# Leaving out the zero state and the unused last state of a chunked scan, adding a residual by transposes, and moving the routing chains

### What does this kernel compute?

```python
# attention, per batch and head (8 heads of 48 features)
for t in range(768):
    state = alpha[t][:, None] * state + outer(k[t], v[t])   # state starts at 0
    y[t] = q[t] @ state
# mixer: x is (2, 768, 384)
u = x + transpose(relu(transpose(x) @ w_tok1) @ w_tok2)
x = u + relu(u @ w_ch1) @ w_ch2
# experts
logits = x @ w_gate                                    # 8 experts
local  = sigmoid(x @ w_local)
e[s]   = argmax(logits[s]) if s == 0 or local[s] < 0.5 else e[s - 1]
out[s] = softmax(logits[s])[e[s]] * (relu(x[s] @ w1[e[s]]) @ w2[e[s]])
```

### What does the change do?

Six things change. The first chunk of a batch makes no product with the zero state. The last chunk of a batch turns no keys, makes no addition to the state and no copies of either; the semaphore counts follow (`carries`, `carried`). The residual comes from a whole copy of the attention's output (`x_whole`) that is added by three transposes per group, behind the token mix's products; ScalarE writes the copy in batch 0, and VectorE adds high and low part for it in batch 1. The first two `U` groups of a batch are interleaved, and in batch 0 the splits of the first channel weights are spread among the later groups. The sticky routing of the first two parts moves out of the token mix of batch 1 and from one place of the channel mix to others, with the expert weights' splits put in other places as well. The very last scatter is waited for behind the tests for overflow tiles.

```diff
...
         if k - 3 in WT_AT:
             steps += [("WT", piece) for piece in WT_AT[k - 3]]
     g, u = token(0)
-    steps += g + [("W", 0)] + weight2(0) + u
+    steps += [("W", 0)] + g + u[:2]
+    for x, y in zip(weight2(0), u[2:]):
+        steps += [y, x]
+    steps += u[2 + FB:]
     mix = sum(channel(0), [])
     attn = [("C", NC)]
     for n in range(NC + 1, NU):
...
     l0, l1, l2 = logits(0), logits(1), logits(2)
     v0, v1, v2, v3 = (rows(ch) for ch in range(NCH))
     steps += [("W", NB), g[0], l0[0], g[1]] + weight2(NB) + l0[1:]
-    steps += [u[0], v0[0], u[1], v0[1]] + turned(0) + [u[2], v0[2]] + u[3:5] + [("M", 0)] + u[5:]
+    steps += [u[0], u[1], v0[0], v0[1], u[2], v0[2]] + u[3:]
 
     def behind(block, n, *extra):
         groups = [y for y in block if y[0] in ("S1", "S2")]
         at = block.index(groups[n]) + 1
         block[at:at] = extra
 
-    behind(c0, 0, l1[0])
-    behind(c0, 1, l1[1])
-    behind(c0, 2, *l1[2:])
-    behind(c0, 5, *turned(1))
-    behind(c0, 6, v1[0])
-    behind(c0, 7, v1[1])
-    behind(c0, 8, v1[2], ("M", 1))
     pieces = [("E", e, c) for e in range(EARLY) for c in range(N_SPLIT)]
-    for n in range(N_SPLIT):
-        behind(c1, n, pieces.pop(0))
+    for x, after in ((c0, (0, 1, 9, 11)), (c1, (0, 1, 4, 6, 7, 9, 10, 11))):
+        for n in after:
+            behind(x, n, pieces.pop(0))
+    behind(c0, 2, *turned(0))
+    behind(c0, 5, ("M", 0))
+    behind(c0, 6, l1[0])
+    behind(c0, 7, l1[1])
+    behind(c0, 8, *l1[2:])
+    behind(c0, 11, v1[0])
+    behind(c1, 0, v1[1])
+    behind(c1, 1, v1[2])
+    behind(c1, 2, *turned(1))
+    behind(c1, 5, ("M", 1))
     steps += c0 + c1
 
     def part(j, ch):
...
     for f in range(FB):
         behind(a, FB + f, ("W2", w, f))
     behind(c, 0, *l2)
-    behind(c, 1, v2[0], *turned(2))
-    behind(c, 2, v2[1])
-    behind(c, 3, ("M", 2))
+    behind(c, 1, v2[0], ("TS", 2), ("TC", 2))
+    behind(c, 2, v2[1], ("T", 2))
     behind(c, 4, v2[2])
+    behind(c, 5, ("M", 2))
     behind(z, 2, *pieces)
     steps += a + b + c + z
 
...
         wc1_at = at[0]
         wc1 = [halves(f"wc1_{i}", KD, FB * P) for i in range(2)]
         wc2 = [halves(f"wc2_{i}", FB, D) for i in range(2)]
+        x_whole = nc.alloc_sbuf_tensor_at("x_whole", [P, NC * D], F32, offset=base + 4 * at[0])[:, :]
+        x_whole = x_whole.rearrange("p (k n) -> p k n", k=NC)
+        assert NC * D == 2 * FB * TW
         hc = halves("hc", FB, TW)
-        identr = take("identr", P, F32R)
         vt_flat = take("vt", KD * NTOK)
         vt = vt_flat.rearrange("p (k t) -> p k t", k=KD)
         wt_raw = vt_flat[:, 0:NC * DT + KT * S]
...
         y2_ok, yrow_ok = sem("y2_ok"), sem("yrow_ok")
         meta_ok = sem("meta_ok")
         scattered = sem("scattered")
+
+        def carries(n):
+
+            return n % NC < NC - 1
+
+        def carried(n):
+
+            return n - n // NC
 
         def wait_drained(eng, n):
             who, count = drained[n]
...
                     if n == NU - 1:
                         pool.wait_ge(pads_out, 16 * 2 * E)
                     if n % NC:
-                        pool.wait_ge(state_ok, 2 * n)
+                        pool.wait_ge(state_ok, 2 * carried(n))
                         pool.wait_ge(later_ok, n + 1)
                         pool.wait_ge(y_ok, n)
                         g.tensor_tensor(faded.rearrange("p (n e) -> p n e", n=NP),
...
                     else:
                         if n:
                             pool.wait_ge(y_ok, n)
-                            pool.wait_ge(state_ok, 2 * n)
+                            pool.wait_ge(state_ok, 2 * carried(n))
                         g.memset(faded, 0.0).then_inc(faded_ok, 1)
                 if s[0] == "M":
                     ch = s[1]
...
                     j = q % 2 * 2 + h
                     g.tensor_copy(dest[:, j:j + 1], xg[q % 2][h][:, D + 1:D + 2]).then_inc(meta_ok, 1)
 
-            def scatter(q, h):
+            def scatter(q, h, landed=True):
                 j = q % 2 * 2 + h
                 pool.wait_ge(meta_ok, 2 * q + h + 1)
                 pool.wait_ge(yrow_ok, 2 * q + h + 1)
                 g.indirect_dma_start(out_rows, bass.IndirectOffsetOnAxis(ap=dest[:, j:j + 1].bitcast(U32), axis=0),
                                      y_out[h], None, bounds_check=NTOK - 1, oob_is_err=False).then_inc(scattered, 16)
-                pool.wait_ge(scattered, (2 * q + h + 1) * 16)
+                if landed:
+                    pool.wait_ge(scattered, (2 * q + h + 1) * 16)
 
             meta(0)
             meta(1)
             for q in range(E):
                 scatter(q, 0)
-                scatter(q, 1)
+                scatter(q, 1, landed=q < E - 1)
                 if q + 2 < E:
                     meta(q + 2)
                 if q == E - 3:
...
             with ExitStack() as used:
                 for o in range(N_OVER):
                     used.enter_context(pool.If(owners[o] < E))
+                    if o == 0:
+                        pool.wait_ge(scattered, 2 * E * 16)
                     meta(E + o)
                     scatter(E + o, 0)
                     scatter(E + o, 1)
+            pool.wait_ge(scattered, 2 * E * 16)
 
 
         @block.scalar
...
                     if n >= 2:
                         act.wait_ge(kn_ok, n - 1)
                     a.copy(flat_steps(aflat[n % 2]), pairs(bank[0][:, :])).then_inc(a_flat, 1)
-                elif kind == "B":
+                elif kind == "B" and carries(s[1]):
                     n = s[1]
-                    act.wait_ge(knT, n + 1)
+                    act.wait_ge(knT, carried(n + 1))
                     if n >= 2:
-                        act.wait_ge(u_ok, n - 1)
+                        act.wait_ge(u_ok, carried(n - 1))
                     src = bank[5] if n < NC else bank[0]
                     a.copy(kt[n % 2], src[:, :]).then_inc(kt_ok, 1)
                 elif kind == "C":
...
                     if n == NC:
                         act.wait_ge(mix_ready, number[("U", 0, CPB - 1, KD - 1)] + 1)
                     src = bank[7] if n < NC else bank[2]
+                    if b == 0:
+                        a.copy(x_whole[:, c, :], src[:, 0:D])
                     a.copy(xt[0][:, c, :], src[:, 0:D]).then_inc(x_hi, 1)
                 elif kind == "WT":
                     hi, _, whole = wt_piece(s[1])
...
                     for j in range(2):
                         d.tensor_tensor(pairs(ms[n % 2][j]), pairs(bank[3 + j][:, :]),
                                         causal.unsqueeze(1).broadcast_to([P, NP, P]), ALU.mult).then_inc(ms_ok, 1)
-                elif kind == "C":
+                elif kind == "C" and carries(s[1]):
                     n = s[1]
-                    dve.wait_ge(u_ok, n + 1)
+                    dve.wait_ge(u_ok, carried(n + 1))
                     dve.wait_ge(faded_ok, n + 1)
                     ub = bank[6] if n < NC else bank[1]
                     for j in range(2):
...
                                     ALU.subtract).then_inc(x_ok, 1)
                 elif kind in ("G", "U", "S1"):
                     g = number[s]
+                    if kind == "G" and s[1] and s[2] == 0:
+                        for c in range(NC):
+                            d.tensor_tensor(x_whole[:, c, :], xt[0][:, c, :].bitcast(F32), xt[1][:, c, :].bitcast(F32),
+                                            ALU.add).then_inc(whole_ok, 1)
                     his[0] += 1
                     dve.wait_ge(mix_hi, his[0])
                     src = group_bank(g)[:, 0:TW]
...
                     n = s[1]
                     pe.wait_ge(kn_ok, n + 1)
                     kb_bank = bank[5] if n < NC else bank[0]
-                    if n < NC:
-                        if n:
-                            pe.wait_ge(kt_ok, n)
-                    else:
-                        pe.wait_ge(a_flat, n + 1)
-                    for p in range(NP):
-                        last = tr(kb_bank[:, p * P:(p + 1) * P], kn[n % 2][:, p * P:(p + 1) * P], ident[:])
-                    last.then_inc(knT, 1)
+                    if carries(n):
+                        if n < NC:
+                            if n:
+                                pe.wait_ge(kt_ok, carried(n))
+                        else:
+                            pe.wait_ge(a_flat, n + 1)
+                        for p in range(NP):
+                            last = tr(kb_bank[:, p * P:(p + 1) * P], kn[n % 2][:, p * P:(p + 1) * P], ident[:])
+                        last.then_inc(knT, 1)
                     pe.wait_ge(qn_ok, n + 1)
                     if n:
                         pe.wait_ge(ms_ok, 2 * n)
...
                     n = s[1]
                     vv = vb[n % 3]
                     pe.wait_ge(in_v[n % 3], 16 * (n // 3 + 1))
-                    pe.wait_ge(kt_ok, n + 1)
-                    if n < NC:
-                        if n:
```

(68 more changed lines are left out.)

### Where does the old version spend its time?

How to read it: one execution, slowest core, us unless ns; L and a number is a source line. 1 busy time by engine, 2 the same in 40 slices (tenths; PEclk the granted TensorE clock), 3 DMA queues, 4 the chain that set the end, 5 groups by cost and what they waited for, 6 DMA issues and landing times.

```text
span 458.0 us, 7580 instructions
## 1 busy us (share of the span) xinstructions
PE 435.7 (95%) x2980; PEld 419.8 (92%) x2980; DVE 271.5 (59%) x529; ACT 164.0 (36%) x323; POOL 75.1 (16%) x96
## 2 busy tenths in 40 slices
PE   4999899999999999999999998999999999999993
PEld 3998889999999989989899997988899999999993
DVE  6878743647548263273659785466366585585620
ACT  2223253232323211152437532235165374474420
POOL 3014130020303000202222200203101112202101
PEclk9999999999999999999999999999999999999998
DMA  9999404934352202951050200243678677541001
GB/s 147 209 229 188 75 18 137 278 53 125 49 136 24 100 2 69 396 190 53 1 155 2 103 1 1 81 144 94 203 262 259 228 244 270 175 165 62 17 15 36
DMA packets 76136, 57.23 MB, mean 125 GB/s; under 512 B 52402, under 2 KB 71630, under 8 KB 76096
## 3 DMA queue, kind: packets, MB, share of 16 engines
q1 hardware_dynamic: 72864, 49.98, 41.6%
q0 software_dynamic: 1792, 4.73, 2.8%
q10 hardware_dynamic: 1440, 1.98, 1.3%
HBM read 48.79 MB, written 8.68 MB: 125 GB/s over the span
## 4 chain that ended last, share of the span: by engine, by line
PE 83%; DVE 7%; DMA 3%; issue 2%; ACT 1%; POOL 1%; SPq 1%; ACTq 0%; DVEq 0%; POOLq 0%
PE bank L1223 22%; PE bank L1225 21%; PE bank L1224 21%; PE bank L1369 4%; PE bank L1338 3%; PE bank L1318 3%; PE bank L1365 2%; PE bank L1354 2%; PE bank L1456 2%; DMA xg<-sorted_rows 1%; DMA qb<-in_q 1%; PE bank L1413 1%; PE bank L1237 1%; PE bank L1330 1%; DVE route_sb L1124 1%
## 5 line engine op out<-in xcount | busy, mean ns | idle before, releaser
L978 DVE TENSOR_TENSOR expert_lo<-expert_raw,expert_hi 128x512 fp32r<-128x512 f32 x96 | 63.6, 699 | 1.6 <-ACT expert_hi L901 1.6
L1077 DVE SCALAR_TENSOR_TENSOR hc_lo<-bank,hc_hi 128x384 fp32r<-128x384 f32 x48 | 26.6, 555 | 44.3 <-ACT hc_hi L855 44.2
L1223 PE MATMUL bank<-hc_hi,wc_hi 128*128 128x384 f32 x144 | 49.7, 345 | 2.1 <-DVE hc_lo L1077 2.1
L855 ACT ACTIVATE hc_hi<-bank 128x384 fp32r<-128x384 f32 x48 | 23.6, 492 | 77.7 <-PE bank L1225 77.4
L1223 PE MATMUL bank<-ut_hi,wc_hi 128*128 128x384 f32 x144 | 49.8, 346 | 1.0 <-DVE vt L1086 1.0
L1225 PE MATMUL bank<-hc_hi,wc_lo 128*128 128x384 f32 x144 | 48.8, 339 | 0.0
L1224 PE MATMUL bank<-hc_lo,wc_hi 128*128 128x384 f32 x144 | 48.7, 338 | 0.0
L1225 PE MATMUL bank<-ut_hi,wc_lo 128*128 128x384 f32 x144 | 48.3, 336 | 0.0
L1224 PE MATMUL bank<-ut_lo,wc_hi 128*128 128x384 f32 x144 | 48.2, 335 | 0.0
L1086 DVE TENSOR_TENSOR vt<-bank,vt 128x384 f32<-128x384 f32 x48 | 26.1, 553 | 30.2 <-PE bank L1225 30.0
L1223 PE MATMUL bank<-expert_hi,hT_hi 128*128 128x384 f32 x128 | 43.8, 342 | 0.2 <-DVE hT_lo L1049 0.2
(11 more groups left out here) (178 smaller groups left out, 989.8 us busy)
## 6 DMA issues: line engine op xcount, KB each, us to landing
expert_raw<-in_moe_w SPq DMA_DIRECT2D x16, 1536.0 KB, 7.1
route_sb<-in_moe_w_ch SPq DMA_DIRECT2D x10, 576.0 KB, 5.2
raw_late<-in_moe_w_ch SPq DMA_DIRECT2D x6, 576.0 KB, 4.7
sorted_rows<-yrow SPq DMA_DIRECT2D x16, 193.0 KB, 4.1
ab<-in_alpha SPq DMA_DIRECT2D x12, 192.0 KB, 5.2
kb<-in_k SPq DMA_DIRECT2D x12, 192.0 KB, 5.1
qb<-in_q SPq DMA_DIRECT2D x12, 192.0 KB, 5.0
vb<-in_v SPq DMA_DIRECT2D x12, 192.0 KB, 4.5
```

The source lines that it names most:

```text
L855: a.activation(hc[0][:, s[3], :], src[:, 0:TW], ACT.Relu).then_inc(mix_hi, 1)
L978: ins = d.tensor_tensor(lo, whole, hi.bitcast(F32), ALU.subtract)
L1077: ins = d.scalar_tensor_tensor(lo, src, 0.0, hi.bitcast(F32), ALU.max, ALU.subtract)
L1223: mm(dst, left[0], right[0], start=start, stop=False)
```

### What were the times without the change?

| | |
|---|---|
| time, median of 3 runs | 459.76 us (458.62 to 460.23) |
| time of the profiled execution | 459.86 us |
| its span | 458.0 us |
| TensorE busy | 435.7 us, 95% of the span |
| VectorE busy | 271.5 us, 59% |
| ScalarE busy | 164.0 us, 36% |
| GpSimd busy | 75.1 us, 16% |
| chain that ended last | TensorE 83%, VectorE 7%, DMA 3% |
| granted TensorE clock over the span | 0.993 |
| one ScalarE pass over 128x384 out of a bank | 492 ns |
| one VectorE subtraction or addition over 128x384 | 553 ns |

### What was predicted before the run?

TensorE was taken to bound the kernel, busy 95% of the span. Terms of 1.7 + 1.8 + 0.4 - 0.5 + 3.5 + 1.7 + 1.0 = 9.6 us saved gave 450.0 us, range 446.5 to 453.0 us.

### What happened to the run time?

Faster: a run takes 1.5% less time than it did.

The changed kernel took 459.77 us (median of 21 runs, 452.07 to 464.82), the kernel before 461.35 us in the same rounds (21 runs, 458.62 to 465.15). The forecast was 450.0 us with a range of 446.5 to 453.0 us, and the time lies above it. The comparison leaves runs more than 1.5% above the fastest out, which here are 17 of the 21 runs of the changed kernel; over what it keeps the ratio is 0.9849 (95% interval 0.9813 to 0.9885).

The account below looks back on a forecast made before the run.

Parts of the forecast that it names:

- Work taken off it shortens the run, except where VectorE paces it: TensorE, whole kernel: removed work counts as time saved; at the first scan's end in batch 0, 0.5 us is given back.
- The moved chains: Sticky-routing chain leaves the token mix, most of 1.7 us waits should go; behind independent products, 1.0 us before row transposes.
- The sum of TensorE's savings: Whole kernel: 1.7 + 1.8 + 0.4 - 0.5 + 3.5 + 1.7 + 1.0 = 9.6 us saved.
- The residual by transposes: 12 residual groups: six identity products (0.62 us) become three transposes (0.33 us), 12 x 0.29 = 3.5 us saved.
- The strongest way to end slower: Copies delay first-scan chunks (2.9 us), additions hold token mix (3.3 us), moved chains open waits of 5 us or more: 461.5 us.
- The extra copies: Whole residual: six ScalarE copies of some 0.49 us, six VectorE additions of some 0.55 us, in slack, charged nothing.
- The last scatter: Kernel's end: the later wait for it may add some tenths of a us; not priced in the sum.

### Why was the prediction wrong?

The main cause, outright: the change does take about 8 us off TensorE's path, but it makes or lengthens pauses of TensorE at two places, behind which the granted clock falls from 2.4 to 1.2 GHz, and by the clock's readings that gives back most of it: 13.3 and 6.6 us in the two profiled runs. At one of the places TensorE waits because the moved routing chain now runs into a GpSimd operation that stops VectorE. The proof is that unread work put into the pauses, at either place, brings the kernel from 459.4 to 459.8 us down to 453 to 454 us, while 14 unread transposes put where TensorE doesn't wait leave it at 460.5 us. (The slot products had 28 such transposes, the end of the scan 18.)

- **The step that failed: "Work taken off it shortens the run, except where VectorE paces it", in a sum that has no term for TensorE's clock.** In that sum a pause costs its own length, and work removed beside a pause is at worst worth nothing. At the end of the first scan VectorE paces the work and both kernels have a pause of 1.2 us. The prediction took off the state products behind it, 0.86 us, as pure gain, and had the key transposes of that stretch vanish into the pause. In the changed kernel a second pause of 0.3 to 0.8 us follows within 2 us of the first, and in both of its profiles the granted clock then read 0.79 over 44 to 68 us: 5.0 us lost where 1 us was saved. With the unused transposes and products put back the kernel took 454.96 us, with the pauses filled 453.96 us.
- **The moved chains: the sign of their waits was wrong.** The forecast had them stand behind products that need nothing of them, with 1.0 us of wait saved. They stand where GpSimd splits the channel weights. The scan of the ranks, two inputs from SBUF, took 3.42 us instead of 1.0, ending 0.8 us after GpSimd's 2.68 us operation, and TensorE waited 1.0 us for the slots and 0.5 us for a sum, twice. By the clock's readings the fall behind the two places cost 8.3 us in one profile and 1.6 to 3.3 us in the others of this arrangement. With the split issued before the block, the scan took 1.0 us, the wait for the slots was 0.3 us, and the kernel 452.2 us in six runs and 455.2 us in six more. What the move is worth by itself stays open: with the chains put back where they were, the runs with the clock up took 452.2 and 453.0 us, no more than with the move, and in the profiles the stretch from batch 1's token mix to the last product was 2.2 us longer, 1.6 us of it by the clock.
- **The sum of TensorE's savings: right up to batch 1's token mix, about 2 us too high behind it.** With the pauses at the slot products filled, the kernel's profiled run kept its clock, and its code is that of the changed kernel up to there. Its first token mix begins at 55.02 us instead of 55.88, its first channel product at 72.63 instead of 77.33, its second token mix at 181.20 instead of 187.28 us: 0.9, 3.8 and 1.4 us gained per stage, where the sum had about 1.3, 3.5 and 1.3. With the weight split moved, the last product begins at 442.24 instead of 449.95 us, 7.7 us earlier, at the same mean clock of 0.993; the sum had 9.6 us. The waits it took off did not all go: 0.8 us of the residual's waits stands elsewhere, and with the split moved a wait of 1.7 us stands before the row transposes in place of the 1.0 us.
- **The residual by transposes: right.** Three took 0.33 us in place of six products' 0.62 us.
- **The strongest way to end slower named the right step and the wrong price.** It had waits of 5 us or more open beside the expert splits. The waits were 1.5 us each beside the weight split; the clock was the price.
- **The extra copies, for which the prediction charged nothing: free, as far as the traces go.** Six ScalarE copies and six VectorE additions opened no wait that is named after them. No run took them away.
- **The last scatter: no change to be seen.** From the start of the last product to the end of the span it was 8.05 us before (449.95 to 458.0) and 8.01 with the waits filled (442.99 to 451.0).

The Trainium skill bears on both mechanisms. In the page "SBUF — State Buffer", section "SBUF: two separate sides", the Trainium skill says that a VectorE operation with two SBUF inputs and a GpSimd operation that reads SBUF exclude each other from one shared pair of ports: whichever starts first has it for its whole length, and the other stands still. The trace agrees: the split began 0.07 us ahead of the scan, which took 3.42 us beside the split's 2.68 us, and 1.0 us once the split was elsewhere. In "TensorE: Matmul & The Clock Gate", section "What's actually happening", the Trainium skill says that the clock has two levels, 1.2 and 2.4 GHz, set by how busy the engine has lately been. The trace agrees as to the levels, with readings of 0.50 behind the pauses and 1.00 with the pauses filled; which pauses bring a fall is read here from the runs alone.

Open: the same pauses don't always end alike. At the end of the first scan, pauses of 1.23 and 0.76 us were followed by the fall to 0.79 in the changed kernel's second profile, and pauses of 1.23 and 0.75 us by a clock of 1.00 in the profile with the slot waits filled, whose code is the same up to there. In the five profiles with unfilled pauses of 1.0 and 0.5 us at the slot products, the first slot products cost 6.7 us of clock in one, 1.7 us in three and nothing in one, and the second 1.6 us in all five. Three profiles with the split moved have a single wait of 1.6 to 1.7 us at 228 to 232 us and no fall behind it. Nor does a fall need a pause close ahead: with the slot waits filled the clock read 0.50 at 295 to 297 us, behind 2.2 us of narrow products for the logits (18 of 128x9), and TensorE had not waited since 279 us.

How often the first place falls can't be read off whole runs. A full fall there alone reads as a mean clock of 0.985 in the profiled run with the split moved (455.27 us). So of that kernel's 12 runs five, at 0.986 or less, may have had one. With the slot waits filled none of six runs was below 0.988. Of the changed kernel's 33 runs 28 had 0.985 or less, but there either place can be the reason. The gains of mending either place, about 6 us each, don't add up: with the split moved and the last chunk's work put back the kernel took 452.7 us. So how the loss divides between the two places can't be told for the median run, only for the profiled ones.

### What carries over to other kernels?

Count a pause of a busy TensorE not by its length but by what the granted clock does behind it: here pauses of 1.0 to 1.2 us with another of 0.3 to 0.8 us close behind cost from nothing to 7 us, run by run. When work is taken off TensorE in a stretch that another engine paces, look what is left to keep it going, and read the clock of several runs and not of one. Before a chain of VectorE steps is moved, look what GpSimd does at the new place: two operations that each read two tensors from SBUF ran one after the other.

### What did the runs show that was not expected?

Adding unread work made the kernel 6.3 us faster: 14 identity transposes at each of two places, 3.8 us of TensorE time together, took it from 459.4 to 453.1 us. The kernel before has a pause of 1.2 us at the end of its first scan too, without the second behind it, and its mean clock was 0.985 or less in only 8 of 45 runs, against 28 of 33 of the changed kernel. And with the split moved, a subtraction of VectorE that elsewhere takes 0.68 us took 2.37 us beside GpSimd's split, and TensorE had no wait from it.
